# Attention inside a fused block: rows back through free columns of the score banks, keys split into high and low parts before their transposition

## The chip, the cores and the metric

One core of a Trainium2 chip runs the whole program: attention, a mixture of experts, and an MLP with layer norm. The metric is device time in microseconds, the median of several runs; less is better.

## What is computed

Four batches, eight heads, 576 positions, head size 64. Attention keeps the scores within `tau` of the row's maximum. Its output feeds a routing to 8 experts (512 to 1024 to 512), whose result feeds layer norm, a 512-2048-512 MLP and a residual sum. The part that matters here:

```python
scale = 1.0 / np.sqrt(q.shape[-1])
scores = scale * np.matmul(q, k.transpose(0, 1, 3, 2))
thresh = np.max(scores, axis=-1, keepdims=True) - tau
scores = np.where(scores >= thresh, scores, -1000000000.0)
scores = scores - np.max(scores, axis=-1, keepdims=True)
attn = np.exp(scores)
attn = attn / (np.sum(attn, axis=-1, keepdims=True) + 1e-09)
return np.matmul(attn, v).astype(np.float32)
```

The logits of the routing are `x @ w_gate` and `x @ w_local`, x being the rows of attention, 512 wide.

## The kernel before

Five engines run programs of their own, written out by hand, and wait for each other by counting semaphores. Only attention (the first 422 us) is touched by the change.

**Pairs, units, tiles.** The 32 heads go as 16 pairs `hp`. Pairs alternate between two sets of buffers, `par` 0 and 1. The 576 positions of a head are four blocks of 128 and a tail of 64. A *tile* is 128 query rows against all 576 keys; a pair has 9 of them (`NT`): tile 2u and 2u+1 are block u of head A and of head B, and tile 8 (`MIX`) holds the tails of both heads. Two tiles make a *unit* u = 0 to 3, tile 8 is unit 4 (64 rows).

**A tile's way.** TensorE scores it (`score_tile`, L722 and L723) into one of two buffers `scores[:, buf, half, 0:288]`, each of two PSUM banks of 512 columns, 288 of them used. VectorE negates it and takes the maximum (`maxima`, L1166, into `s_neg` and `negm`), GpSimd makes the threshold (`threshold`, L515), ScalarE the exponential (`exp_tile`, L987), VectorE the masked weights and their sum (`mask`, L1175). TensorE transposes the weights (`transpose_tile`, L734; for the second tile of a unit also a tail, L738, which waits for GpSimd's `tail_beside`, L556), and ScalarE copies them out (`take_transposes`, L994).

**A unit's way.** TensorE multiplies the transposed weights with the values into bank `pvo` (`value_product`, L756 and L759). ScalarE copies it to `o_sb` (`take_product`, L1000). TensorE brings it back into rows and multiplies with the routing weights in the same matmul (`rows_back`, L766, 146 columns), into other columns of `pvo`. VectorE scales these rows by the inverse sums into `x_pair` (`take_rows`, L1197; VectorE alone counts `s_x`). The next `value_product` waits for `s_x`, so `pvo` is in use until VectorE has the rows.

**Queries and keys as sums of two.** Scores are taken with float32r operands. Queries are split into high and low, q1T and q2T. `kT` stacks a head's keys: its high part in 64 partitions, its low part in the other 64. For this the raw queries and keys of the next pair are transposed by TensorE into bank `bankx` in three fills (`prepare`, L779; `PREP`): the keys (4 transposes) in step 0, the queries (4) in step 2, the tails (2) in step 4. ScalarE takes the high parts out (L1007, L1012, L1017, L1018), and VectorE the low parts as the bank minus the high part (`low_key`, L1204; `low_query`, L1208), one step later.

**The order.** Every engine goes through steps i = 0 to 8 of a pair. In step i TensorE scores tile i+2 (steps 7 and 8: tiles 0 and 1 of the next pair), transposes tile i-1 and runs the products of units 0, 1, 2 in steps 3, 5, 7, of unit 3 in step 0 and of unit 4 in step 2 of the next pair. `rows_back` stands one step behind its product (steps 4, 6, 8, 1, 3). VectorE in step i does maxima(i+1), then mask(i), and the rows in the same steps as `rows_back`; in step 3 they stand ahead of mask(3). Engines are strictly in order, so whoever waits holds up all behind it.

**SyncE's queue.** For each pair hp it issues in order: `load_heads` of queries and keys (L401, L404; six DMAs, after the buffers' last fills), `second_copy` of pair hp-1 (L419, L420: queries copied to the other 64 partitions, after ScalarE's high parts), `load_v` (L412, L415) and `store_pair` of pair hp-2 (L426, L428; three DMAs, after all five units of rows). Scores of a pair's tile 0 wait for the second copy (`s_dup`). The loop:

```python
for par in range(2):
    hp = g * 2 + par
    sp.wait_ge(s_xfull, (hp - 1) * len(PREP))
    load_heads(sp, q_h, q_raw, hp, par)
    load_heads(sp, k_h, k_raw, hp, par)
    second_copy(hp - 1, 1 - par)
    sp.wait_ge(s_pv, (hp - 1) * NU)
    load_v(hp, par)
    store_pair(hp - 2, par)
```

**GpSimd** also splits the first expert's weights during pairs 1 to 8, a piece of 256 columns per step (`first_piece`, L580 and L583), and later whole halves of 4096 columns (`split_half`, L620 and L622).

Of the kernel before, what the change touches and what calls it, by code (L numbers as in the profile page):

```python
# [14 lines left out]
F32 = mybir.dt.float32  # L15
# [14 lines left out]
def build(nc, q, k, v, tau, w_gate, w_local, w1, w2, g_ln, w_ch1, w_ch2, out):  # L30
# [44 lines left out]
    with keep:  # L75
# [13 lines left out]
        pool_ready = sb(keep, "pool_ready", [P, 1])  # L89
# [54 lines left out]
        sb(route, "slots_and_rows", [P, 4 * SET + 2 * D + 2 * PITCH + RING * D])  # L144
        id_wg = sb(route, "id_wg", [P, PPB, 2, XW])
# [103 lines left out]
        s_xfree = sem("s_xfree")  # L249
        s_scores = sem("s_scores")  # L250
# [84 lines left out]
        O_COLS, X_COLS = slice(0, P), slice(2 * P, 2 * P + 2 * XW)  # L335
# [54 lines left out]
        last_o, last_x = scores[:, 0, 0, :], scores[:, 0, 1, :]  # L390
# [17 lines left out]
        def _(sp):  # L408
# [8 lines left out]
            def second_copy(hp, par):  # L417
                sp.wait_ge(s_xhi, (hp + 1) * HI_STEPS)
# [35 lines left out]
            with sp.Fori(1, HP // 2) as g:  # L454
                for par in range(2):
                    hp = g * 2 + par
                    sp.wait_ge(s_xfull, (hp - 1) * len(PREP))
# [37 lines left out]
        def _(pool):  # L495
# [68 lines left out]
            def add_logits(hp, par):  # L564
# [3 lines left out]
                for h in range(2):  # L568
                    pool.wait_ge(s_lg, hp * 2 + h + 1)
                    pool.tensor_tensor(pool_ready[:, :], one[:, :], one[:, :], ALU.mult)  # L570
# [15 lines left out]
            def step(hp, par, splits, has_prev=True):  # L586
                for i in range(NT):
# [8 lines left out]
                    if has_prev and i == 5:  # L596
                        add_logits(hp - 1, 1 - par)

            step(0, 0, False, False)
# [15 lines left out]
            def split_half(s, slot, half):  # L615
# [3 lines left out]
                pool.tensor_tensor(pool_ready[:, :], one[:, :], one[:, :], ALU.mult)  # L619
# [81 lines left out]
        def _(pe):  # L701
            def score_tile(hp, i, par):
                n = hp * NT + i
                ge(pe, s_negm, n - 1)
                if i == 0:
                    pe.wait_ge(s_xfree, (hp + 1) * len(PREP))
# [4 lines left out]
                    else:  # L711
                        pe.wait_ge(s_dup[1], (hp // 2 + 1) * 32)
                buf = (par + i) % 2
# [27 lines left out]
            def value_product(hp, u, par, out):  # L741
# [3 lines left out]
                if out is pvo:  # L745
                    ge(pe, s_x, hp * NU + u)
# [16 lines left out]
            def rows_back(hp, u, o, out):  # L763

                pe.wait_ge(s_o, hp * NU + u + 1)
# [734 lines left out]
```

## Time and profile before

| | us |
|---|---|
| median of 3 runs | 1176.67 (1175.1 to 1178.06) |
| the profiled execution, its time | 1177.51 |
| its span, first to last instruction | 1175.7 |
| attention, to the last rows (L1197) | 421.7 |
| mean granted TensorE clock, share of full | 0.963 |

The page gives busy time by engine over the whole span. For a loop like this one, the timeline of one pair and the list of waits say more: the first shows which instruction stood still, the second who ended it.

### The profile page before, as it was taken

Reading aid. Unit: us, or ns where it says so; the run is one execution under the profiler, and the core shown is the slowest. Engines: PE = TensorE matmul, PEld = TensorE weight load, DVE = VectorE, ACT = ScalarE, POOL = GpSimd, SP = SyncE. Lnnn points to the kernel's source line nnn. Section 1 sums busy time; section 2 is a strip of 40 time slices with the busy share of each in tenths; the row PEclk is TensorE's granted clock in tenths of the full one; section 3 lists DMA queues with packets and bytes.
Section 4 is the critical chain, followed back from the end, with each engine's and each line's share of the span. In section 5 each row is a group of like instructions: output and inputs, shape, how many; then the busy total and the mean of one; then the engine's idle time right before and its main releaser. Section 6 shows DMA issues by size and latency. Waiting matters only on the chain.

```text
span 1175.7 us, 21158 instructions
## 1 busy us (share of the span) xinstructions
PE 1072.3 (91%) x6850; PEld 931.6 (79%) x6851; DVE 519.5 (44%) x1314; ACT 387.6 (33%) x726; POOL 466.1 (40%) x572
## 2 busy tenths in 40 slices
PE   6788788888877949999999999999999999999996
PEld 5677677777766837888888888798989989898995
DVE  7677776777777772223232233361322313131110
ACT  6556665666666641112111122230111102021110
POOL 4455554533333419488769996020101010010000
PEclk9889998998999868999999999999999999999999
DMA  8222222232222507946554645000101000010000
GB/s 220 57 61 50 50 56 55 66 73 52 50 50 60 175 23 235 356 148 198 177 180 155 218 145 177 28 28 18 37 9 46 1 29 26 18 36 9 18 1 27
DMA packets 111522, 100.36 MB, mean 85 GB/s; under 512 B 81728, under 2 KB 81728, under 8 KB 110976
## 3 DMA queue, kind: packets, MB, share of 16 engines
q1 hardware_dynamic: 98496, 71.01, 20.4%
q0 software_dynamic: 4880, 16.00, 4.4%
q10 hardware_dynamic: 8112, 12.89, 3.5%
q8 instruction: 21, 0.34, 0.1%
q14 instruction: 13, 0.11, 0.0%
HBM read 73.43 MB, written 22.03 MB: 81 GB/s over the span
## 4 chain that ended last, share of the span: by engine, by line
PE 75%; issue 7%; SPq 7%; ACT 4%; DVE 3%; DMA 2%; DVEq 0%; ACTq 0%; POOL 0%
PE scores L950 6%; PE scores L949 6%; PE scores L951 6%; PE scores L863 4%; PE scores L865 4%; PE ptr L863 4%; PE scores L864 4%; PE ptr L865 4%; PE ptr L864 4%; PE pvo L756 4%; PE ptr L734 3%; PE bankx L863 3%; PE pvo L863 3%; PE bankx L865 3%; PE pvo L865 3%
## 5 line engine op out<-in xcount | busy, mean ns | idle before, releaser
L692 POOL DMA_INDIRECT out<-xm x18 | 17.7, 985 | 356.7 <-DVE xm L1471 356.7
L515 POOL TENSOR_TENSOR thr<-tau_sb,negm 128x1 f32<-128x1 f32 x144 | 81.2, 564 | 164.7 <-DVE s_neg L1166 163.3
L987 ACT ACTIVATE e_sb<-s_neg,negm 128x576 f32<-128x576 f32 x144 | 111.9, 777 | 71.2 <-DVE s_neg L1166 71.0
L1139 ACT ACTIVATE hTc<-scores 128x384 fp32r<-128x384 f32 x96 | 46.9, 492 | 253.7 <-PE scores L951 248.7
L950 PE MATMUL scores<-xnT,w_hl 128*128 128x384 f32 x384 | 129.2, 337 | 0.0
L949 PE MATMUL scores<-xnT,w_hl 128*128 128x384 f32 x384 | 129.2, 336 | 0.0
L951 PE MATMUL scores<-xnT,w_hl 128*128 128x384 f32 x384 | 129.2, 336 | 0.0
L622 POOL TENSOR_TENSOR w_hl<-w_raw,w_hl 128x4096 fp32r<-128x4096 f32 x14 | 126.7, 9053 | 1.1
L722 PE MATMUL scores<-kT,q1T 128*128 128x288 f32 x320 | 109.2, 357 | 14.0 <-DMA q1T<-q1T 10.4
L1166 DVE TENSOR_SCALAR_CACHE_REDUCE s_neg<-scores 128x576 f32<-128x576 f32 x144 | 107.9, 749 | 10.4 <-PE scores L723 9.0
L1457 DVE SCALAR_TENSOR_TENSOR hTc<-scores,hTc 128x384 fp32r<-128x384 f32 x96 | 53.0, 555 | 127.1 <-ACT hTc L1139 127.0
L994 ACT COPY pT<-ptr 128x512 f32<-128x512 f32 (+1 forms) x144 | 91.7, 637 | 44.5 <-PE ptr L734 30.4
L1175 DVE SCALAR_TENSOR_TENSOR p_two<-s_neg,thr,e_sb 128x576 f32<-128x576 f32 x128 | 105.0, 820 | 2.0
L723 PE MATMUL scores<-kT,q2T 128*128 128x288 f32 x320 | 94.4, 310 | 0.0
L756 PE MATMUL pvo<-pT,v_raw 128*64 128x128 f32 x1264 | 89.9, 290 | 0.0
L734 PE MATMUL ptr<-ident,p_two 128*128 128x128 f32 x512 | 83.4, 288 | 5.9 <-ACT pT L994 5.3
L722 PEld LDWEIGHTS scores<-kT,q1T 128*128 128x128 f32 x320 | 64.4, 201 | 26.1 <-issue 11.4
L863 PE MATMUL scores<-w_hl,xT 128*128 x200 | 81.4, 407 | 2.5 <-DVE xT L1372 2.5
L756 PEld LDWEIGHTS pvo<-pT,v_raw 128*64 128x64 f32 x1264 | 71.0, 149 | 15.2 <-issue 15.2
L863 PE MATMUL ptr<-w_hl,hT 128*128 x200 | 80.9, 405 | 0.9 <-DVE hT L1430 0.9
L766 PE MATMUL pvo<-id_wg,o_sb 128*128 (+1 forms) x158 | 37.6, 322 | 46.8 <-ACT o_sb L1000 46.8
L865 PE MATMUL scores<-w_hl,xT 128*128 x200 | 79.3, 397 | 0.0
(226 smaller groups left out, 2304.9 us busy)
## 6 DMA issues: line engine op xcount, KB each, us to landing
w_raw<-in_moe_w SPq DMA_DIRECT2D x16, 2048.0 KB, 9.4
w_raw<-in_moe_w_ch SPq DMA_DIRECT2D x4, 2048.0 KB, 8.9
y_sorted<-y_sb ACTq DMA_DIRECT2D x25, 256.5 KB, 3.6
x_sorted<-ring SPq DMA_DIRECT2D x23, 256.0 KB, 5.4
xg<-x_sorted ACTq DMA_DIRECT2D x23, 256.0 KB, 5.7
q1T<-q1T SPq DMA_DIRECT2D x30, 144.0 KB, 2.4
q_raw<-in_q SPq DMA_DIRECT2D x32, 128.0 KB, 2.4
v_raw<-in_v SPq DMA_DIRECT2D x32, 128.0 KB, 2.4
```

Source lines behind the costliest of these rows:

```text
L622: pool.tensor_tensor(w_hl[:, slot, 1, c], w_raw[:, c], w_hl[:, slot, 0, c].bitcast(F32), ALU.subtract).then_inc(w_sp[half], 1)
L722: pe.matmul(o, q1T[:, par, c], kT[:, par, h, cols], start=(x == 0), stop=False)
L734: mm = pe.transpose(weights_out[:, c * P:(c + 1) * P], p[:, c * P:(c + 1) * P], ident[:, :])
L756: mm = pe.matmul(o, v_raw[:, par, c, h, :], weights[:, block[h] + c, cols[h]], start=(c == 0), stop=False)
L863: pe.matmul(o, hi, w_hi, start=first, stop=False)
L865: return pe.matmul(o, lo, w_hi, start=False, stop=last)
L949: pe.matmul(o, w_lo, xnT[:, 0, c, :], start=(c == 0), stop=False)
L950: pe.matmul(o, w_hi, xnT[:, 0, c, :], start=False, stop=False)
L951: mm = pe.matmul(o, w_hi, xnT[:, 1, c, :], start=False, stop=(c == KC - 1))
L987: act.activation(e_sb[:, (par + i) % 2, :], s_neg[:, i % 3, :], ACT.Exp, bias=negm[:, m:m + 1], scale=-1.0).then_inc(s_exp, 1)
L1166: dve.tensor_scalar(s_neg[:, i % 3, :].rearrange("p (a c) -> p a c", a=2), scores[:, (par + i) % 2, :, 0:HALF], -1.0, None, ALU.mult, ALU.min,
L1175: dve.scalar_tensor_tensor(p_of(i), s_neg[:, i % 3, :], thr[:, m:m + 1], e_sb[:, (par + i) % 2, :], ALU.is_le, ALU.mult, accum_out=rowsum[ ...
```

## The change

**Rows back.** `rows_back` writes to columns 288 to 433 of the second bank of a score buffer (`X_COLS`), which the scores don't use. It is issued right ahead of the scores of the tile that shares the buffer (`BACK`: unit 0 with tile 7 of its own pair; units 1, 2, 3, 4 with tiles 0, 2, 4, 5 of the next pair). VectorE takes the rows right behind that tile's maxima. The product of unit 4 moves from step 2 to step 1. `value_product` now waits only for ScalarE's copy (`s_o`) to use `pvo` again. `o_sb` is used in turn with two buffers, and the scores of the buffer's next tile wait for the rows as well (`buffer_free`).

**Keys.** GpSimd copies the raw keys of a pair to float32r and subtracts them from the raw ones, into `k_hl` in the order high A, low A, low B, high B (`split_keys`, 640 columns each), for pair hp+2 in step 7 of pair hp, and for pair 1 ahead of everything. TensorE transposes high and low together, so that the bank comes out as `kT` wants it and ScalarE alone takes it out. The fills are now the queries (4 transposes, step 0), keys A (4, step 2), keys B (4, step 3) and the tails (3, step 4): 15 instead of 10. VectorE's `low_key` is left for pair 0 only.

```diff
+            def split_keys(hp, par):
+                pool.wait_ge(s_qk[par], (hp // 2 + 1) * (16 * 6))
+                if not isinstance(hp, int) or hp > 1:
+                    pool.wait_ge(s_xfull, hp * FILLS)
+                pool.tensor_tensor(pool_ready[:, 1:2], one[:, :], one[:, :], ALU.mult)
+                pool.tensor_copy(k_hl[:, :, 0:4:3, :], k_raw[:, par, :, :, :]).then_inc(s_khi, 1)
+                pool.wait_ge(s_khi, hp)
+                pool.tensor_tensor(k_hl[:, :, 1:3, :], k_raw[:, par, :, :, :], k_hl[:, :, 0:4:3, :].bitcast(F32),
+                                   ALU.subtract).then_inc(s_khl, 1)
...
                     if has_prev and i == 5:
                         add_logits(hp - 1, 1 - par)
+                    if more_keys and i == 7:
+                        split_keys(hp + 2, par)
...
+            def buffer_free(hp, i):
+                ge(pe, s_negm, hp * NT + i - 1)
+                if i in (0, 2, 4, 6, 7):
+                    units = {0: 1, 2: 2, 4: 3, 6: 4, 7: 5}[i]
+                    if not isinstance(hp, int) or hp > 0:
+                        pe.wait_ge(s_x, (hp - 1) * NU + units)
...
             def score_tile(hp, i, par):
-                n = hp * NT + i
-                ge(pe, s_negm, n - 1)
+                buffer_free(hp, i)
                 if i == 0:
...
+                if i in BACK:
...
+                    back_beside(hp, i, par)
                 buf = (par + i) % 2
...
                 if out is pvo:
-                    ge(pe, s_x, hp * NU + u)
+                    ge(pe, s_o, hp * NU + u)
...
                 for i in range(NT):
                     if i < NT - 1:
                         maxima(hp, i + 1, par)
-                    elif has_prep:
-                        maxima(hp + 1, 0, 1 - par)
-                    if has_prev and i == 3:
-                        take_rows(hp - 1, NU - 1, 1 - par, pvo[:, X_COLS])
+                        if i + 1 in BACK:
+                            rows_beside(hp, i + 1, par)
+                    else:
+                        if has_prep:
+                            maxima(hp + 1, 0, 1 - par)
+                        rows_beside(hp + 1, 0, 1 - par)
                     mask(hp, i, par)
```

**In the built program.** TensorE, steps 2 to 3 of a pair, before: transposes of tile 1 (L734, L738), the product of unit 4 (64 columns), the fill with queries, and at once its `rows_back` (L766).

```order
L734 MATMUL ptr<-ident,p_two 128x128 [waits s_pt,s_prob]
L734 MATMUL ptr<-ident,p_two 128x128 x3
L737 ISA
L738 MATMUL ptr<-ident,p_two 128x128 [waits s_beside]
L756 MATMUL pvo<-pT,v_raw 64x64 [waits s_x,s_pt]
L756 MATMUL pvo<-pT,v_raw 64x64 x7
L759 MATMUL pvo<-pT,v_tail 64x64 x2
L368 REGISTER_ALU
L779 MATMUL bankx<-ident,q_raw 128x128 [waits s_xfree]
L779 MATMUL bankx<-ident,q_raw 128x128 x3
L766 MATMUL pvo<-id_wg,o_sb 128x146 [waits s_o]
```

The change, step 1: the product of unit 4 (L819, L822) waits for `s_o`, and the next unit's `rows_back` (L742) heads tile 4.

```order
L387 REGISTER_ALU [waits s_pt]
L819 MATMUL pvo<-pT,v_raw 64x64 [waits s_o]
L819 MATMUL pvo<-pT,v_raw 64x64 x7
L822 MATMUL pvo<-pT,v_tail 64x64 x2
L387 REGISTER_ALU
L742 MATMUL scores<-id_wg,o_sb 128x146 [waits s_o,s_x,s_negm]
```

And its steps 2 to 3: the first fill with split keys (L852) stands between, and unit 4's own `rows_back` heads tile 5.

```order
L840 REGISTER_ALU
L848 REGISTER_ALU [waits s_xfree]
L852 MATMUL bankx<-ident,k_hl 128x128 [waits s_khl]
L852 MATMUL bankx<-ident,k_hl 128x128 x3
L387 REGISTER_ALU
L742 MATMUL scores<-id_wg,o_sb 128x146 [waits s_o,s_negm]
```

Between the product and its `rows_back` there is now a score tile, another unit's `rows_back`, a set of transposes and a fill.

VectorE, steps 3 and 4, before: maxima(4), the rows of unit 4 (64 partitions), mask(3), the low queries (L1208), maxima(5).

```order
L1164 REGISTER_ALU
L1166 TENSOR_SCALAR s_neg,negm<-scores 128x576 [waits s_prob,s_scores]
L1197 TENSOR_TENSOR x_pair<-pvo,rinv 64x146 [waits s_rinv,s_back]
L1175 SCALAR_TENSOR_TENSOR p_two,rowsum<-s_neg,thr,e_sb 128x576 [waits s_tp,s_thr,s_exp]
L1213 REGISTER_ALU
L1208 SCALAR_TENSOR_TENSOR q2T<-bankx,q1T 64x512 [waits s_xhi]
L1213 REGISTER_ALU
L1208 SCALAR_TENSOR_TENSOR q2T<-bankx,q1T 64x512 [waits s_xhi]
L1164 REGISTER_ALU
L1166 TENSOR_SCALAR s_neg,negm<-scores 128x576 [waits s_prob,s_scores]
```

After:

```order
L1242 REGISTER_ALU
L1244 TENSOR_SCALAR s_neg,negm<-scores 128x576 [waits s_prob,s_scores]
L1270 REGISTER_ALU
L1275 TENSOR_TENSOR x_pair<-scores,rinv 128x146 [waits s_rinv,s_back]
L1253 SCALAR_TENSOR_TENSOR p_two,rowsum<-s_neg,thr,e_sb 128x576 [waits s_tp,s_thr,s_exp]
L1242 REGISTER_ALU
L1244 TENSOR_SCALAR s_neg,negm<-scores 128x576 [waits s_prob,s_scores]
L1275 TENSOR_TENSOR x_pair<-scores,rinv 64x146 [waits s_rinv,s_back]
L1253 SCALAR_TENSOR_TENSOR p_two,rowsum<-s_neg,thr,e_sb 128x576 [waits s_tp,s_thr,s_exp]
```

The rows of unit 4 are now behind maxima(5), with those of unit 3 behind maxima(4), and the low queries are gone from between (they are now in step 1, where the low keys were).

GpSimd, steps 7 and 8 in the pairs after the eighth, after: the split (L611, L612, L614) stands between threshold(7) and threshold(8) (L535).

```order
L535 TENSOR_TENSOR thr<-tau_sb,negm 128x1 [waits s_negm]
L608 ISA
L610 REGISTER_ALU [waits s_qk1]
L611 TENSOR_TENSOR pool_ready<-one 128x1 [waits s_xfull]
L612 CAST k_hl<-k_raw 128x5x2x64
L614 TENSOR_TENSOR k_hl<-k_raw,k_hl 128x5x128 [waits s_khi]
L534 REGISTER_ALU
L535 TENSOR_TENSOR thr<-tau_sb,negm 128x1 [waits s_negm]
L576 TENSOR_TENSOR p_two<-p_two,one 128x64 [waits s_tp,s_prob]
L582 TENSOR_SCALAR rsum<-rowsum 128x2
```

The split waits for all six loads of the pair (`s_qk`); threshold(8) and the tail copy of tile 7 (L576) are queued behind it.

## Rows read from the trace of the kernel before

**Rows 1.** The page, busy time (us), share of the span, instructions.

```profile
PE 1072.3 (91%) x6850; PEld 931.6 (79%) x6851; DVE 519.5 (44%) x1314; ACT 387.6 (33%) x726; POOL 466.1 (40%) x572
```

**Rows 2.** VectorE's timeline: start us, duration, engine, line, operation, count [idle before, releaser].

```profile
34.50 0.76 DVE L1166 TENSOR_SCALAR_CACHE_REDUCE s_neg<-scores 128x576 f32<-128x576 f32 x1 [3.06 <-PE scores L723]
...
216.13 0.75 DVE L1166 TENSOR_SCALAR_CACHE_REDUCE s_neg<-scores 128x576 f32<-128x576 f32 x1
...
218.84 0.31 DVE L1197 TENSOR_TENSOR x_pair<-pvo,rinv 128x146 f32<-128x146 f32 x1 [1.14 <-PE pvo L766]
...
224.12 0.31 DVE L1197 TENSOR_TENSOR x_pair<-pvo,rinv 128x146 f32<-128x146 f32 x1 [1.79 <-PE pvo L766]
...
229.99 0.30 DVE L1197 TENSOR_TENSOR x_pair<-pvo,rinv 64x146 f32<-64x146 f32 x1 [1.71 <-PE pvo L766]
...
230.95 1.39 DVE L1208 SCALAR_TENSOR_TENSOR q2T<-bankx,q1T 64x512 fp32r<-64x512 f32 x2
232.37 0.76 DVE L1166 TENSOR_SCALAR_CACHE_REDUCE s_neg<-scores 128x576 f32<-128x576 f32 x1
...
241.09 0.76 DVE L1166 TENSOR_SCALAR_CACHE_REDUCE s_neg<-scores 128x576 f32<-128x576 f32 x1 [0.75 <-PE scores L723]
...
395.73 0.75 DVE L1166 TENSOR_SCALAR_CACHE_REDUCE s_neg<-scores 128x576 f32<-128x576 f32 x1
```

**Rows 3.** Waits between 43 and 395 us: who for whom, us in total, times, longest.

```profile
DVE x_pair L1197 <- PE pvo L766: 80.4, 53, 2.4
...
PE pvo L766 <- ACT o_sb L1000: 46.2, 28, 2.7
...
PE scores L722 <- DMA q1T<-q1T: 6.7, 9, 1.6
```

**Rows 4.** SyncE's queue, timeline of its DMA issues.

```profile
230.64 0.99 SPq L426 DMA_DIRECT2D x_rows<-x_pair  x2
...
236.33 0.62 SPq L404 DMA_DIRECT2D k_raw<-in_k  x1
...
237.65 0.59 SPq L420 DMA_DIRECT2D q1T<-q1T  x1
```

**Rows 5.** The line of the second copy, L420: from issue to landing.

```profile
DMA to landing us min/median/max: 2.4/2.5/4.2
```

**Rows 6.** TensorE's weight loads, timeline.

```profile
215.97 0.85 PEld L756 LDWEIGHTS pvo<-pT,v_raw 128*64 128x64 f32 x16 [0.17 <-issue]
...
217.21 0.19 PEld L722 LDWEIGHTS scores<-kT,q1T 128*128 128x128 f32 x1 [0.17 <-issue]
...
217.72 0.49 PEld L734 LDWEIGHTS ptr<-ident,p_two 128*128 128x128 f32 x4
...
225.47 0.55 PEld L756 LDWEIGHTS pvo<-pT,v_raw 128*64 128x64 f32 x16 [0.17 <-issue]
...
226.21 0.42 PEld L779 LDWEIGHTS bankx<-ident,q_raw 128*128 128x128 f32 x4
```

**Rows 7.** ScalarE's timeline, the high parts of the queries.

```profile
227.94 1.21 ACT L1012 ACTIVATE q1T<-bankx 64x512 fp32r<-64x512 f32 x2
```

**Rows 8.** GpSimd's split of the expert weights, L620 and L622: ns min/median/max.

```profile
L620 POOL CAST w_hl<-w_raw x14: 3602/3610/3619, 498.5 to 711.6; 128x4096 fp32r<-128x4096 f32 x14
...
L622 POOL TENSOR_TENSOR w_hl<-w_raw,w_hl x14: 9032/9052/9075, 502.1 to 715.3; 128x4096 fp32r<-128x4096 f32 x14
```

**Rows 9.** DMA issues, KB each, median us from issue to landing.

```profile
k_raw<-in_k SPq DMA_DIRECT2D x15, 32.0 KB, 2.3
```

**Rows 10.** Stretches A:B: its us, busy time of each engine, granted clock, DMA share.

```profile
98.50:101.90 3.40, 0.69 (x5) 0.46 (x5) 1.98 (x7) 2.93 (x6) 1.57 (x3) 1.00 0.38 87
101.90:105.30 3.40, 3.40 (x22) 3.06 (x23) 2.86 (x6) 0.98 (x2) 1.12 (x3) 0.50 0.32 75
136.00:139.40 3.40, 1.85 (x20) 1.50 (x20) 2.47 (x9) 1.83 (x3) 1.74 (x4) 1.00 0.33 77
```

**Rows 11.** Waits between 395 and 425 us.

```profile
DVE x_pair L1197 <- PE pvo L766: 8.1, 7, 3.1
```

More of the change, by code:

```diff
@@ L777, in prepare @@
                     parts = [(j * P, {"k": k_raw, "q": q_raw}[use], j) for j in range(NJ - 1)]
-                for at, raw, j in parts:
-                    mm = pe.transpose(bank[:, at:at + P], raw[:, par, j, :, :].rearrange("p h d -> p (h d)"), ident[:, :])
+                for x, (at, raw, j) in enumerate(parts):
+                    mm = pe.transpose(first_bank[use][:, at:at + P], raw[:, 0, j, :, :].rearrange("p h d -> p (h d)"), ident[:, :])
+                    if x == len(parts) - 1 or use == "k" and x == 0:
+                        mm.then_inc(s_xfull, 1)
+            def prepare(hp, use, par):
+                pe.wait_ge(s_xfree, filled(hp, use))
+                q_block = [q_raw[:, par, j, :, :] for j in range(NJ)]
+                if use == "q":
+                    pe.wait_ge(s_qk[par], (hp // 2 + 1) * (16 * 6))
+                    parts = q_block[0:NJ - 1]
+                elif use == "tails":
+                    parts = [k_hl[:, NJ - 1, 0:2, :].bitcast(F32), k_hl[:, NJ - 1, 2:4, :].bitcast(F32), q_block[NJ - 1]]
+                else:
+                    pe.wait_ge(s_khl, hp + 1)
+                    h = ["keys A", "keys B"].index(use)
+                    parts = [k_hl[:, j, h * 2:h * 2 + 2, :].bitcast(F32) for j in range(NJ - 1)]
+                for x, part in enumerate(parts):
+                    mm = pe.transpose(bankx[:, x * P:(x + 1) * P], part.rearrange("p h d -> p (h d)"), ident[:, :])
                 mm.then_inc(s_xfull, 1)
@@ L800, in step @@
                 for i in range(NT):
-                    if has_prev and i == 3:
-                        rows_back(hp - 1, NU - 1, o_sb[:, 0, :], pvo[:, X_COLS])
                     if i + 2 < NT:
@@ new lines, in high @@
+            def high(hp, use, par):
+                act.wait_ge(s_xfull, filled(hp, use) + 1)
+                if use == "q":
+                    for rows, body, tail in HEADS:
+                        act.activation(q1T[rows, par, body], bankx[rows, :], ACT.Copy, scale=SCALE).then_inc(s_xhi, 1)
+                elif use == "tails":
+                    for h in range(2):
+                        act.copy(kT[:, par, h, BODY:S], bankx[:, TAILS[h]])
+                    for rows, body, tail in HEADS:
+                        act.activation(q1T[rows, par, tail], bankx[rows, TAILS[2]], ACT.Copy, scale=SCALE).then_inc(s_xhi, 1)
+                else:
+                    act.copy(kT[:, par, ["keys A", "keys B"].index(use), 0:BODY], bankx[:, :]).then_inc(s_xfree, 1)
@@ L1023, in _ @@
             act.wait_ge(s_zero, 5)
[L1024 to L1027 removed]
+            first_highs()
+            act.wait_ge(s_xhi, q_highs(1))
             act.copy(q1T[B_ROWS, 0, 0:S], q1T[A_ROWS, 0, 0:S]).then_inc(s_first, 1)
@@ L1050, in step @@
                         if has_prep and i == SLOT[use]:
-                            for h in range(2):
-                                high(hp + 1, use, 1 - par, bankx, h)
+                            high(hp + 1, use, 1 - par)
             exp_tile(0, 0, 0)
```

201 lines of the change are left out of this document (117 added, 84 removed).

## The prediction

> **What bounds the kernel now.** The page comes first: TensorE is busy for 91% of the span [rows 1], but that is an average over stages. The change touches attention alone (the first 422 us), so the rest counts as unchanged. In attention the 16 head pairs form a loop. I call a *turn* the time from one pair's first maxima (L1166, tile 0) to the next pair's. Pair 1 starts at 34.50 and pair 15 at 395.73 [rows 2]: 14 turns in 361.2 us, 25.80 each.
>
> The waits between 43 and 395 us say what opens the gaps [rows 3]: VectorE waits 80.4 us for `rows_back` (L766), TensorE 46.2 us for ScalarE's copy `o_sb`. That is one serial chain per unit of work: product, `o_sb`, `rows_back`, `x_pair`, each queued directly behind the last. A third, smaller wait looks harmless: TensorE waits 6.7 us for a DMA, `q1T<-q1T`.
>
> The turn that starts at 216.13 shows how these waits fit [rows 2]. It has two parts.
>
> Part one runs from maxima(0), 216.13, to the end of the last unit's rows (L1197 with 64 partitions), 229.99 + 0.30 = 230.29: 14.16 us. In it VectorE stands still 1.14, 1.79 and 1.71 us for `rows_back`.
>
> Part two is not arithmetic at all. SyncE waits for those rows, then issues in order three stores (from 230.64), six loads (the last at 236.33) and the two copies of the next pair's queries, the last at 237.65 [rows 4]. It lands 2.5 us later [rows 5], at 240.15, 9.86 us after the rows. Only then may TensorE score the next pair's tile 0, and maxima(0) follows at 241.09, 0.94 later. Part two is 10.80, and 14.16 + 10.80 = 24.96 is the turn of this pair. So **the queue of SyncE closes the loop**, and shortening steps outside part one is worth nothing.
>
> **The change, part by part.**
>
> *Rows back in the score banks.* `rows_back` gets columns of its own in a score bank and stands a step or more farther behind its product (for the last unit the product moves a step earlier instead), so neither TensorE nor VectorE meets it while ScalarE still empties `pvo`. In part one 1.14 + 1.79 + 1.71 = 4.64 us of VectorE's waits go. But the last unit's rows move too: they stood behind maxima(4), now they stand behind maxima(5). Maxima(5) now starts at 232.37, which is 16.24 after maxima(0) [rows 2].
>
> *Low keys.* VectorE loses two 64x512 and two 64x64 subtractions. Within part one the two big query operations take the place of the key operations, and the 1.39 us of queries between mask(3) and maxima(5) (row at 230.95) go. VectorE alone could then start maxima(5) at 16.24 - 4.64 - 1.39 = 10.2.
>
> *TensorE becomes what part one waits for.* From the landing of the copies to the end of scores(5) it must issue, by starts of its weight loads [rows 6]: six score tiles at 0.51 (217.21 to 217.72) = 3.1; four `rows_back` at 0.30 = 1.2; five groups of transposes at 0.46 and three tail transposes at 0.11 = 2.6; two long products at 1.24 with their issue gap (215.97 to 217.21) = 2.5; a short one at 0.74 (225.47 to 226.21); two fills of `bankx` at 0.42 = 0.8; about six more issue gaps at 0.17 = 1.0. Sum 12.0. Maxima(0) comes 0.94 + 0.30 after the landing (one `rows_back` now stands ahead of scores(0)), which leaves 10.8. I add 0.7 because the short product needs `pvo` emptied, and ScalarE does that only behind the two query copies of 1.21 us [rows 7], which now sit one step earlier. Maxima(5) starts at 11.5; its 0.76 and the rows' 0.30 give part one 12.6, against 14.16.
>
> *Part two* keeps its nine DMAs ahead of the second copy and gains 0.30 for that `rows_back`, less overlap: 11.05. The turn at full clock is 12.6 + 11.05 = 23.65, 1.3 under the 24.96 of the same kind.
>
> *Five more transposes per pair* (15 against 10: keys B and one more of the tails) cost 5 x 0.11 = 0.55 us of TensorE. All five stand behind scores(5), beside part two, where TensorE waits for the DMA anyway: 0. If part two ever shrinks, they come back as path.
>
> *GpSimd's split* is a new wait chain. In step 7 it waits for the keys two pairs ahead, copies 640 elements and subtracts 640. By the rows for 4096 [rows 8] that is 0.56 + 1.41; with 0.5 for the small operation ahead and the gaps, 2.5 us. These keys are SyncE's sixth load (236.33 [rows 4]) and land after 2.3 us [rows 9], 8.34 us after the rows; the split ends at 10.9. Queued behind it are threshold(8), wanted by mask(8), and the tail copy for transposes(7). Mask(8) is due behind maxima(0) and one set of rows: 11.05 + 0.76 + 0.30 = 12.1. The split is hidden with 1.2 us to spare. Nearest rows for a price if it weren't: from 0 to the 2.5 us itself per turn. I take 0. In the first eight pairs an earlier piece of the expert weights ends long before the keys land.
>
> *ScalarE* makes eight evacuations per pair as before, over more partitions; I take 0, bound by the unchanged 512 columns of a row, at worst one row, 0.6 us, and outside part one.
>
> *The clock.* Granted clock moves between its two levels. From 98.5 to 101.9 TensorE did 0.69 us of work, waiting for `o_sb`; the next stretch ran at 0.50, 1.2 GHz [rows 10]. The change takes out exactly that pause, 2.7 us at its longest [rows 3]. It leaves another: TensorE should be done with step 6 about 2.3 us before the copies land, where it waited 1 to 1.6 us until now. If the clock falls there, the slow stretch hits the start of part one, where TensorE has no slack any more. Real turns are 25.80 - 24.96 = 0.84 above the undisturbed one. I take 1.05 for after, within 0 (it never falls) and 2.0 (it falls every turn and takes both the 0.5 of a slow scores(0) and 1.5 of the work behind). That gives 24.7.
>
> **The sum.** 14 turns x (25.80 - 24.7) = 15.4. Pair 15 has no preparation; at the end VectorE waits 8.1 us for rows, 3.1 of them behind the last tile [rows 11]. Of the other 5.0 I take 1.0 as gain, as TensorE's work fills the rest. Pair 0: GpSimd now splits pair 1's keys ahead of its first threshold, some 0 to 1 us, hidden by the 3.06 us that VectorE waits at 34.50 [rows 2]: 0. Gain 16.4 against the profiled execution's 1177.5 (span 1175.7): 1161.1. The median of the three runs, 1176.7, lies 0.8 lower; I give 1161.
>
> **The rivals.**
>
> A, *the forecast*: 1153 to 1169, with the clock term between 0.5 and 1.6.
>
> B, *the clock stays up*. For it: the one pause that a fall can be seen to follow is taken out. Turn 23.65: 14 x 2.15 + 1 = 31, 1146.
>
> C, *the wait moves*. `rows_back` for the last unit now stands ahead of scores(5), and the split ahead of threshold(8). Each works only if ScalarE's `o_sb`, or the keys, arrive early enough. Being late by 1.1 us more than counted in either place eats the gain; for the split that means 1.2 + 1.1 = 2.3 us of stretching. Against it: one whole step of slack for `o_sb`. Time 1176.
>
> D, *slower: part one runs at half clock*. Place: TensorE between scores(0) and scores(5). If two slow stretches like the one at 101.9 [rows 10] follow each pause, 6.8 us together, they do 3.4 us of work less: maxima(5) at 14.9, turn 14.9 + 0.76 + 0.30 + 11.05 + 0.5 = 27.5, 14 x 1.7 = 24 longer, 1200. It decides from maxima(5) at 13.7 on, since 13.7 + 1.06 + 11.05 = 25.8. For it: the rows move behind one more maxima, so the loop through SyncE is longer by construction. Against it: the stretch from 136.0, with the pause for the DMA and 1.85 us of work, was followed by full clock [rows 10]. One of the two pauses shown was followed by a fall and one wasn't, so D gets some 0.13, a fall in each turn being needed.
>
> The Trainium skill, page "TensorE: Matmul & The Clock Gate", section "Part 4: PE-mode transpose", says that a transpose doesn't count as busy in the way that keeps TensorE at full clock. It speaks for D: the change puts five more transposes in front of the pause, and if they count as idle, the clock falls in every turn and the time is that of D, 1200. The trace neither shows nor excludes it.
>
> **How the numbers follow.** A 0.62, B 0.16, C 0.09, D 0.13. This kernel's measurement tells 0.3% (3.5 us) from no change. Faster by more: A and B, 0.78. Same: C, 0.09. Slower: D, 0.13. The range reaches from B to C, 1147 to 1177, and leaves out D and a little of B.
>
> **What would show it.** Right: VectorE's wait `x_pair <- L766` near nothing; maxima(5) of a middle pair 11 to 12 us after maxima(0); last rows to landing still 9.9; the largest single wait of a turn is `q1T<-q1T` before scores(0), on TensorE 2 to 3 us; threshold(8) done before maxima(0) ends. Wrong: maxima(5) beyond 13.7 (D), or idle time of VectorE put down to GpSimd's `thr` (C), or turns near 23.6 with a clock of 1.00 throughout (B). A change outside attention would break the whole frame.

## The result and the profile after

The changed kernel takes 1170.02 us (median of 7 runs, 1168.11 to 1172.79); the kernel before took 1177.94 us on the same chip (7 runs, 1172.66 to 1178.37). The ratio is 0.9946, 95% interval 0.9927 to 0.9964: faster by 7.9 us, where 16.4 were forecast. The time lies in the range given, the gain is just under half of the forecast. The profiled execution took 1168.11 us, 9.4 less than that of the kernel before; its span is 1166.2 us.

The page: TensorE's share hardly moves, and VectorE has 26.6 us less to do than in [rows 1].

```profile
PE 1073.6 (92%) x6925; PEld 939.9 (81%) x6926; DVE 492.9 (42%) x1254; ACT 383.7 (33%) x726; POOL 474.7 (41%) x617
```

The waits between 43 and 390 us (who for whom, us in total, times, longest) answer to [rows 3]:

```profile
DVE s_neg L1244 <- PE scores L786: 85.3, 51, 4.4
...
PEld scores L742 <- DMA q1T<-q1T: 40.6, 13, 3.8
PE scores L742 <- DMA q1T<-q1T: 37.5, 13, 3.6
```

VectorE's 80.4 us for `rows_back` are gone. What stands there instead is 85.3 us for scores, and behind the longest of these waits the small one of before: TensorE now waits 37.5 us for the copies of the queries, 13 times, where it waited 6.7.

VectorE's timeline of the turn that starts at 186.74 (pair 7) answers to [rows 2]; L1244 are the maxima, L1275 the rows:

```profile
186.74 0.76 DVE L1244 TENSOR_SCALAR_CACHE_REDUCE s_neg<-scores 128x576 f32<-128x576 f32 x1 [3.08 <-PE scores L786]
...
198.24 0.75 DVE L1244 TENSOR_SCALAR_CACHE_REDUCE s_neg<-scores 128x576 f32<-128x576 f32 x1
...
198.92 0.30 DVE L1275 TENSOR_TENSOR x_pair<-scores,rinv 64x146 f32<-64x146 f32 x1
...
210.89 0.76 DVE L1244 TENSOR_SCALAR_CACHE_REDUCE s_neg<-scores 128x576 f32<-128x576 f32 x1 [3.55 <-PE scores L786]
```

Maxima(5) starts 11.50 after maxima(0), and part one ends at 199.22, 12.48 after it. SyncE's queue behind these rows, as in [rows 4], with its landing as in [rows 5]:

```profile
199.65 0.99 SPq L445 DMA_DIRECT2D x_rows<-x_pair  x2
...
205.06 0.62 SPq L423 DMA_DIRECT2D k_raw<-in_k  x1
...
206.40 0.60 SPq L439 DMA_DIRECT2D q1T<-q1T  x1
```

```profile
DMA to landing us min/median/max: 2.4/2.5/3.8
```

And TensorE's weight loads meanwhile:

```profile
205.78 0.14 PEld L801 LDWEIGHTS ptr<-ident,p_two 128*128 128x128 f32 x1
208.92 0.50 PEld L742 LDWEIGHTS scores<-id_wg,o_sb 128*128 128x128 f32 x2 [3.00 <-DMA q1T<-q1T]
209.33 0.34 PEld L785 LDWEIGHTS scores<-kT,q1T 128*128 128x128 f32 x1
```

The copies land 9.70 after the rows. Up to here all is as forecast. But TensorE stood still for 3.00 us, not 2.3, and what it then does takes 0.34 us a load where [rows 6] have 0.19: it runs at half clock. Maxima(0) comes 1.97 after the landing instead of 0.94.

Stretches A:B (its us, busy time of PE, PEld, DVE, ACT, POOL with counts, granted clock, DMA share, GB/s) show the two kinds of turn:

```profile
180.90:184.30 3.40, 1.77 (x13) 1.53 (x13) 2.46 (x8) 2.31 (x4) 1.54 (x4) 1.00 0.64 145
184.30:187.70 3.40, 2.15 (x24) 1.99 (x26) 0.96 (x4) 0.59 (x1) 2.93 (x7) 1.00 0.19 47
205.10:208.50 3.40, 1.06 (x9) 0.82 (x8) 2.23 (x7) 1.63 (x3) 1.05 (x4) 1.00 0.75 173
208.50:211.90 3.40, 2.98 (x14) 2.63 (x16) 1.01 (x4) 0.27 (x1) 2.23 (x5) 0.50 0.00 0
```

The pause that ends at 185.55 (3.12 us by the weight loads) was followed by full clock (2.4 GHz), the one that ends at 208.92 (3.00 us) by 0.50 (1.2 GHz), for 6.8 us. A stretch doesn't begin just at the end of its pause; this one begins 0.4 us ahead of it. Of the 13 pauses ahead of pairs 2 to 14, 2.7 to 3.6 us long, 10 were followed by such a stretch of 3.4 or 6.8 us. In all, TensorE spends 54.6 us between pairs 1 and 15 at half clock, against 53.7 in the kernel before. The amount is the same, the place isn't: before, the stretches followed the pause for `o_sb`, at the end of part one [rows 10], and covered the start of part two; now they cover scores(0) and the start of part one. There, a turn behind a stretch of 6.8 us reaches maxima(1) at 4.4 instead of 2.4 and ends part one at 14.5 to 14.7 instead of 12.5; behind one of 3.4 us it ends at 13.4 to 13.7.

GpSimd's split, in the same turn:

```profile
207.50 0.19 POOL L611 TENSOR_TENSOR pool_ready<-one 128x1 f32<-128x1 f32 x1 [2.27 <-DMA k_raw<-in_k]
207.63 0.72 POOL L612 CAST k_hl<-k_raw 128x640 fp32r<-128x640 f32 x1
208.43 1.53 POOL L614 TENSOR_TENSOR k_hl<-k_raw,k_hl 128x640 fp32r<-128x640 f32 x1
209.92 0.19 POOL L535 TENSOR_TENSOR thr<-tau_sb,negm 128x1 f32<-128x1 f32 x1
```

The keys are there 8.3 us after the rows and the split takes 2.46; threshold(8) is done before maxima(0) starts. It is hidden.

Where the gain came from, by the profiled executions (in sum 9.6 us of span):

| | forecast | measured |
| --- | --- | --- |
| turns 1 to 13 | 13 x 1.1 = 14.3 | 334.82 - 329.03 = 5.8 |
| turn 14 | 1.1 | 26.41 - 21.81 = 4.6 |
| pair 15, to its last rows | 1.0 | 25.94 - 26.76 = -0.8 |
| pair 0, and all behind attention | 0 | 0.3 - 0.3 = 0.0 |

### The profile page after: what moved, and what is told of

It is laid out like the page before. It is cut to its first block, busy times and chain, and to the rows that moved or that the text cites. A ratio compares the mean times of both kernels' runs of the same rounds, so it can differ in the third digit from the quotient of the medians.

```text
span 1166.2 us, 21515 instructions
## 1 busy us (share of the span) xinstructions
PE 1073.6 (92%) x6925; PEld 939.9 (81%) x6926; DVE 492.9 (42%) x1254; ACT 383.7 (33%) x726; POOL 474.7 (41%) x617
## 3 DMA queue, kind: packets, MB, share of 16 engines
q1 hardware_dynamic: 98496, 71.01, 20.6%
## 4 chain that ended last, share of the span: by engine, by line
PE 73%; SPq 8%; issue 7%; DVE 5%; DMA 3%; POOL 2%; ACT 1%; DVEq 0%; POOLq 0%; ACTq 0%
PE scores L1021 6%; PE scores L1023 6%; PE scores L1022 6%; PE scores L935 4%; PE scores L937 4%; PE ptr L935 4%; PE scores L936 4%; PE ptr L937 4%; PE ptr L936 4%; SPq L420 3%; PE pvo L819 3%; PE bankx L935 3%; PE pvo L935 3%; PE bankx L937 3%; PE pvo L937 3%
## 5 line engine op out<-in xcount | busy, mean ns | idle before, releaser
L729 POOL DMA_INDIRECT out<-xm x18 | 17.7, 984 | 356.7 <-DVE xm L1570 356.7
L1244 DVE TENSOR_SCALAR_CACHE_REDUCE s_neg<-scores 128x576 f32<-128x576 f32 x144 | 108.2, 751 | 97.9 <-PE scores L786 97.0
L819 PE MATMUL pvo<-pT,v_raw 128*64 128x128 f32 x1264 | 88.7, 287 | 9.3 <-ACT o_sb L1073 9.3
L535 POOL TENSOR_TENSOR thr<-tau_sb,negm 128x1 f32<-128x1 f32 x144 | 52.4, 364 | 105.4 <-DVE s_neg L1244 102.9
L819 PEld LDWEIGHTS pvo<-pT,v_raw 128*64 128x64 f32 x1264 | 70.4, 148 | 25.0 <-issue 19.1
L935 PE MATMUL scores<-w_hl,xT 128*128 x200 | 81.4, 407 | 2.5 <-DVE xT L1471 2.5
L935 PE MATMUL ptr<-w_hl,hT 128*128 x200 | 80.9, 404 | 0.9 <-DVE hT L1529 0.9
L937 PE MATMUL scores<-w_hl,xT 128*128 x200 | 79.4, 397 | 0.0
L936 PE MATMUL scores<-w_hl,xT 128*128 x200 | 79.1, 396 | 0.0
L937 PE MATMUL ptr<-w_hl,hT 128*128 x200 | 78.4, 392 | 0.0
```

Of the source, the lines that this page charges most:

```text
L819: mm = pe.matmul(o, v_raw[:, par, c, h, :], weights[:, block[h] + c, cols[h]], start=(c == 0), stop=False)
L935: pe.matmul(o, hi, w_hi, start=first, stop=False)
L936: pe.matmul(o, hi, w_lo, start=False, stop=False)
L937: return pe.matmul(o, lo, w_hi, start=False, stop=last)
L1244: dve.tensor_scalar(s_neg[:, i % 3, :].rearrange("p (a c) -> p a c", a=2), scores[:, (par + i) % 2, :, 0:HALF], -1.0, None, ALU.mult, ALU.min,
```

## The experiments

The theory: the two parts do what they were said to do, and the missing gain is the clock after the pause for the copies, a pause that SyncE's queue makes. "Mean turn" is that of turns 3 to 13, by the starts of maxima(0); it is 25.52 for the kernel before and 25.08 for the changed one. All times are medians, with the ratio to the kernel before on the same chip.

| kernel | us | ratio, 95% | mean turn | half clock, pairs 1 to 15 |
| --- | --- | --- | --- | --- |
| changed | 1170.0 | 0.9946 (0.9927-0.9964) | 25.08 | 54.6 |
| changed, 18 products in the pause | 1148.5 | 0.9763 (0.9744-0.9781) | 23.52 | 3.4 |
| changed, 22 transposes in it | 1147.6 | 0.9760 (0.9742-0.9778) | 23.52 | 0.0 |
| changed, 9 products in it | 1152.2 | 0.9777 (0.9754-0.9801) | 23.95 | 13.6 |
| before, 20 products in its own pause | 1178.2 | 1.0003 (0.9990-1.0016) | 25.38 | 10.2 |
| rows back alone | 1196.5 | 1.0162 (1.0147-1.0177) | 27.28 | 92.0 |
| rows back alone, 30 products | 1168.2 | 0.9935 (0.9917-0.9954) | 25.06 | 0.0 |
| keys alone | 1165.2 | 0.9906 (0.9891-0.9921) | 24.82 | 23.6 |
| copies first: before | 1159.7 | 0.9865 (0.9841-0.9890) | 24.17 | 13.7 |
| copies first: keys alone | 1151.9 | 0.9785 (0.9766-0.9805) | 24.08 | 17.7 |
| copies first: changed | 1110.3 | 0.9436 (0.9423-0.9448) | 20.79 | 2.6 |
| copies first: rows back alone | 1101.6 | 0.9368 (0.9351-0.9386) | 20.14 | 3.3 |
| the last, and copies first at the start | 1096.6 | 0.9316 (0.9297-0.9335) | 20.14 | 0.0 |

### The clock: TensorE kept busy in the pause

```
                if i == 0:
                    pe.wait_ge(s_xfree, (hp + 1) * FILLS)
+                   if not isinstance(hp, int) or hp > 0:
+                       for _ in range(18):
+                           pe.matmul(bankx[:, 0:HALF], q1T[:, 1 - par, 0:P], kT[:, 1 - par, 0, 0:HALF], start=True, stop=True)
```

> The changed kernel with 18 more products of 128x288 (some 2.4 us of TensorE at full clock, their result is never read) in its pause of 2.7 to 3.0 us ahead of scores(0), before it waits for the copies. They do no useful work and are there for the clock alone. Theory 1 (the half-clock stretches begin because of that pause, and they are the 0.8 to 1.7 us per turn that the sum missed): no half-clock stretch between pairs 3 and 14, turns of 23.6 to 24.1 instead of 25.3, so 14 to 20 us less than the changed kernel, 1150 to 1157. Rival 1 (the clock falls for something else): the stretches stay, and the products cost their own overhang, 1170 to 1185. Rival 2 (the clock is up, but something else sets the turn): no stretch, turns above 24.6.

And the same with `for _ in range(22): pe.transpose(bankx[:, 0:P], q1T[:, 1 - par, 0:P].bitcast(F32), ident[:, :])`:

> The same pause filled with 22 transposes of 128x128 in place of products, again some 2.4 us of TensorE whose result is never read. Theory 1 (what matters is that TensorE isn't idle, a transpose counts like a product): as the run with products, 1150 to 1157. Rival, by the Trainium skill's page on TensorE and its clock gate, section on PE-mode transposes: they count as idle, so the stretches stay as in the changed kernel or grow, 1168 to 1190.

Measured: 1148.5 and 1147.6, both just below the range of theory 1. The stretch from 43 to 390 us of the changed kernel, of the one with products, and of the one with transposes:

```profile
43.00:390.00 347.00, 299.35 (x2861) 264.77 (x2862) 239.35 (x712) 217.61 (x433) 172.59 (x420) 0.93 0.27 65
```

```profile
43.00:390.00 347.00, 327.22 (x3295) 293.05 (x3295) 251.83 (x750) 229.92 (x455) 179.53 (x441) 1.00 0.29 71
```

```profile
43.00:390.00 347.00, 328.53 (x3367) 294.14 (x3362) 250.68 (x749) 228.62 (x452) 179.36 (x440) 1.00 0.29 71
```

Work that nobody needs makes the kernel 22 us faster: the granted clock is 1.00 instead of 0.93, and a turn is 23.52 instead of 25.08. TensorE's timeline with the transposes, which leave 0.71 us of the pause:

```profile
220.20 2.43 PEld L768 LDWEIGHTS bankx<-ident,q1T 128*128 128x128 f32 x22
223.34 0.30 PEld L742 LDWEIGHTS scores<-id_wg,o_sb 128*128 128x128 f32 x2 [0.71 <-DMA q1T<-q1T]
```

So the clock term of the changed kernel is 25.08 - 23.52 = 1.56 us a turn. Transposes keep the clock up as well as products do. The rule of the Trainium skill, page "TensorE: Matmul & The Clock Gate", section "Part 4: PE-mode transpose", that a transpose doesn't count as busy in that way, had been a reason for the slower rival; for the transposes of this kernel the runs contradict it, and the measurement decides.

Half of the products:

> The changed kernel with 9 products of 128x288 (1.2 us) in place of 18 in its pause ahead of scores(0), so that 1.5 to 1.8 us of it stay. Theory 1 (the longer the pause, the more often a fall follows; pauses of 1.7 to 1.84 us in the run with the keys alone were followed by a stretch of 3.4 us in 5 of 14 turns): a few short stretches, turns of 23.7 to 24.4, 1148 to 1160. Rival (any pause of over 1 us is followed by a fall): stretches in each turn, 1163 to 1173.

Measured 1152.2. From pair 4 to 14 the pauses that are left are 1.5 to 1.7 us long, and 2 of the 11 were followed by a stretch of 3.4 us; those turns took 24.9 and 25.0, the others up to turn 13 23.4 to 23.7. How often a fall followed a pause of TensorE (lengths by its matmuls), one place in each kernel:

| pause, us | where | followed by half clock |
| --- | --- | --- |
| 4.8 to 5.2 | rows back alone | 13 of 13 |
| 2.7 to 3.6 | changed | 10 of 13 |
| 2.6 to 2.7 | before, for `o_sb` | 11 of 14 |
| 2.6 to 2.7 | before with the copies first, for `o_sb` | 2 of 14 |
| 1.7 to 1.8 | keys alone, for `o_sb` | 5 of 14 |
| 1.7 to 1.9 | keys alone with the copies first, for `o_sb` | 4 of 14 |
| 1.5 to 1.7 | 9 products | 2 of 11 |
| up to 0.8 | 18 products, 22 transposes, from pair 4 on | 0 of 22 |

In the changed kernel, with its pause filled in part or in full, a longer pause was followed by a fall more often. But the length alone doesn't decide: the same pause of the kernel before, 2.6 to 2.7 us, was followed by one 11 times of 14, and 2 times of 14 once SyncE's order (below) was turned. What else decides is open.

The kernel before, with its own pause filled, in front of the last unit's `rows_back`:

```
                    if has_prev and i == 3:
+                       ge(pe, s_negm, hp * NT + 4)
+                       for _ in range(20):
+                           pe.matmul(scores[:, (par + 5) % 2, 1, HALF:BANK], q1T[:, par, 0:P], kT[:, par, 0, 0:BANK - HALF],
+                                     start=True, stop=True)
                        rows_back(hp - 1, NU - 1, o_sb[:, 0, :], pvo[:, X_COLS])
```

> The kernel before with 20 products of 128x224 (some 2.1 us of TensorE, never read) in its own pause of 2.6 to 2.7 us, where TensorE waits for o_sb ahead of the last unit's rows_back. Theory 1 (its half-clock stretches follow that pause, and cost it what the turns of 25.2 to 26.4 have over the undisturbed 24.96): turns of 24.9 to 25.1, no or few stretches, 1163 to 1170. So the changed kernel with its pause filled (1148) would stand to this as the forecast put the undisturbed turns, 24.96 to 23.65: 14 x 1.3 + 1 = 19 us apart. Rival (its clock hardly costs it, TensorE having slack there): within 5 us of the kernel before, 1172 or more.

Measured 1178.2, no gain. From pair 4 on there is no stretch left:

```profile
117.61:370.58 252.97, 224.83 (x2212) 194.85 (x2211) 190.44 (x551) 161.16 (x310) 114.15 (x271) 1.00 0.25 58
```

The kernel's time is the rival's, and so is the price. Turns 4 to 13 take 25.30 on average, against 25.56 in the kernel before: with its half clock gone a turn is 0.26 us shorter. (In the kernel as a whole that is lost again, mostly since turns 1 to 3 are 3.4 us longer in sum than before. They begin behind pauses of 2.4 to 4.2 us for the copies, with half clock behind these.)

25.30 is also what an undisturbed turn of the kernel before takes, and not the 24.96 of the prediction. TensorE's scores(0) at both ends of the turn of 216.13:

```profile
214.80 0.40 PE L722 MATMUL scores<-kT,q1T 128*128 128x288 f32 x1 [0.35 <-DMA q1T<-q1T]
240.15 0.40 PE L722 MATMUL scores<-kT,q1T 128*128 128x288 f32 x1 [1.57 <-DMA q1T<-q1T]
```

From one landing of the copies to the next the turn takes 25.35 (25.33 to 25.35 in the three turns of this kind). The 24.96 went from maxima(0) to maxima(0), and the first of these came 1.33 behind its scores(0), as VectorE was still at work, the second 0.94. The two lines also show why half clock is cheap here. It falls into part two, which SyncE's queue bounds: at full clock TensorE has 1.57 us to spare before the copies land, and behind a stretch of half clock 0 to 0.35. So about 54 us of half clock cost this kernel 0.2 to 0.3 us a turn, and the changed kernel 1.56. With both pauses filled the two kernels are 30 us apart. It is the other half of the answer: the same amount of half clock was cheap before and is dear now.

### The parts apart

Rows back alone: the changed kernel with `PREP = ["k", "q", "tails"]` in slots 0, 2, 4 and the kernel before's `prepare`, `high` and `low`, without `split_keys`.

> Only the first part of the change: rows_back in the score banks; keys are prepared as in the kernel before, with their low parts subtracted on VectorE from the bank. Theory 1 (part one is bound by TensorE once the o_sb waits are gone, the rest by SyncE's queue): maxima(5) at 11.3 to 12.5 us, turns as of the changed kernel within 0.4 us, so 1165 to 1177, about all of the small gain is here. Rival (VectorE binds part one, so that the two parts help only together): maxima(5) later than 13, and a time within 3 us of the kernel before.

Measured 1196.5, slower than the kernel before: the time lies outside both ranges, though maxima(5) at 14.4 to 14.5 is where the rival had it. VectorE and TensorE in the turn that starts at 226.58, then three stretches:

```profile
239.65 1.39 DVE L1241 SCALAR_TENSOR_TENSOR q2T<-bankx,q1T 64x512 fp32r<-64x512 f32 x2
241.07 0.76 DVE L1199 TENSOR_SCALAR_CACHE_REDUCE s_neg<-scores 128x576 f32<-128x576 f32 x1
```

```profile
252.02 0.50 PEld L718 LDWEIGHTS scores<-id_wg,o_sb 128*128 128x128 f32 x2 [5.23 <-DMA q1T<-q1T]
```

```profile
226.58:250.10 23.52, 19.67 (x195) 17.18 (x193) 18.66 (x55) 16.14 (x31) 13.81 (x31) 0.94 0.22 50
250.10:256.90 6.80, 4.87 (x30) 4.26 (x30) 1.80 (x6) 0.59 (x1) 0.71 (x3) 0.50 0.18 45
256.90:277.40 20.50, 16.87 (x173) 14.87 (x171) 16.85 (x49) 15.56 (x30) 6.95 (x20) 1.00 0.26 58
```

The two query subtractions stand between maxima(4) and maxima(5), the rows behind them, and so the whole of SyncE's queue is later by as much while TensorE is long done: it waits 5 us, and every turn has its 6.8 us of half clock. These are nearly the numbers of the prediction's slower rival (maxima(5) at 14.9, turns of 27.5, 1200), in a kernel with half of the change.

> The first part of the change alone (rows_back in the score banks, keys as before), with 30 products of 128x288 (4.0 us) in its pause of 5.0 us ahead of scores(0). Alone it took 1196.5 with 6.8 us of half clock in every turn. Theory 1 (that loss is the clock after the pause): no half clock, turns of 24.3 to 25.3 instead of 27.3, 1155 to 1170. Rival (its place behind maxima(5) and the two query subtractions cost the time by themselves): turns stay above 26, 1180 to 1197.

Measured 1168.2, mean turn 25.06, maxima(5) at 12.9 to 13.0. With its pause filled the first part alone is no longer slow: 2.2 of its 27.28 us a turn were the clock. But part one still takes 14.0 to 14.1, and the turn is close to the undisturbed one of the kernel before (25.3). 12.5 for part one needs the queries out of that place, which is what the second part does.

Keys alone: the kernel before with `split_keys` and the changed kernel's `prepare`, `high` and `low`.

> Only the second part: GpSimd splits the keys, both parts come stacked through TensorE; rows_back stays in pvo directly behind ScalarE's copy. Theory 1 (the chain product, o_sb, rows_back, x_pair sets part one, and VectorE's low keys only fill its waits): VectorE's waits for rows_back grow by what it no longer does, part one stays at 14.0 to 14.7, and the time is 1173 to 1181. Rival (VectorE's time binds): part one shorter by 1 us, turns by 0.7 to 1, 1163 to 1168.

Measured 1165.2; theory 1 is wrong, the rival's time came, though not by its reason. VectorE and TensorE still wait for each other (43 to 390 us):

```profile
DVE x_pair L1251 <- PE pvo L799: 89.7, 66, 3.6
PE pvo L799 <- ACT o_sb L1049: 34.4, 28, 1.8
```

VectorE's wait grew, as theory 1 said. But ScalarE's two query copies of 1.2 us [rows 7] no longer stand ahead of the last unit's `o_sb`: TensorE's longest wait for it falls from 2.7 to 1.8, part one ends at 12.4 to 13.8 from pair 3 on, and only 5 of 14 pauses are followed by a fall.

### SyncE's queue

```
+            def load_pair(hp, par):
+                ...
+                load_heads(sp, q_h, q_raw, hp, par)
+                load_heads(sp, k_h, k_raw, hp, par)
+            def rest(hp, par):
+                sp.wait_ge(s_pv, (hp - 1) * NU)
+                load_v(hp, par)
+                second_copy(hp, par)
+                store_pair(hp - 2, par)
+            load_pair(2, 0)
+            second_copy(1, 1)
+            with sp.Fori(1, HP // 2 - 1) as g:
+                for par in range(2):
+                    load_pair(g * 2 + par + 1, 1 - par)
+                    rest(g * 2 + par, par)
+            ...
```

The waits inside `load_pair` are those of the loop that it replaces. The loads go ahead of the values, a pair earlier, and the copies ahead of the stores.

> The changed kernel with SyncE's order alone turned: the loads of the pair after next are issued a pair earlier, and the two copies of the next pair's queries stand ahead of the three stores, so nothing but the queries themselves holds them back. Theory 1 (SyncE's queue closes the loop and hides most of the change): the copies are issued some 16.3 us after maxima(0), right behind ScalarE's tail copies, and land at about 19.3, when TensorE is just done with step 6; the pause of 3.0 us before scores(0) goes and with it the falls of the clock; a turn is 20.4 to 21.3 us instead of 25.06, so 14 x 4.2 = 59 us less than the changed kernel, 1105 to 1118. Rival 1 (the clock falls whatever pauses there are): the copies land as early, but slow stretches stay and eat a good part; turns 22 to 23.5, 1130 to 1150. Rival 2 (the queue is not what holds the loop): under 5 us of difference.

Measured 1110.3, theory 1 in its numbers. SyncE's queue and TensorE in the turn that starts at 183.19:

```profile
199.69 0.50 SPq L438 DMA_DIRECT2D q1T<-q1T  x1
200.23 0.60 SPq L439 DMA_DIRECT2D q1T<-q1T  x1
201.20 1.01 SPq L445 DMA_DIRECT2D x_rows<-x_pair  x2
```

```profile
202.54 0.14 PEld L810 LDWEIGHTS ptr<-ident,p_two 128*128 128x128 f32 x1
202.73 0.30 PEld L751 LDWEIGHTS scores<-id_wg,o_sb 128*128 128x128 f32 x2
```

The second copy is issued 17.0 us after maxima(0) instead of 19.7, and lands as TensorE is done with step 6. From pair 2 on there is no half clock, and from 80 to 320 us TensorE waits for nothing but `o_sb`, 0.7 us a turn: its own work is the turn. Of the 59.7 us against the changed kernel, 22.4 are what filling the pause gave; the other 37.3 are waiting that is gone.

> The kernel before with the same turn of SyncE's order. Its TensorE pauses only 1.79 us before scores(0) in the turn at 216.13, and the waits for rows_back in part one stay. Theory 1: a turn is shorter by 1.0 to 1.8 us, 14 x 1.5 = 21, so 1150 to 1163; and the difference between this and the changed kernel in the same order (some 45 us) is what the change is worth when the queue doesn't hide it. Rival 1 (clock): the falls follow the pauses for o_sb, which stay; the same time as theory 1. Rival 2 (the queue is not what holds the loop): within 5 us of the kernel before.

> The first part of the change alone, in SyncE's turned order (copies ahead of stores, loads a pair earlier). Theory 1 (without the queue, what is left is VectorE's and TensorE's own work, and the first part alone takes the waits for rows_back): turns of 21.3 to 22.5 at full clock, 1122 to 1140, against 1160 for the kernel before and 1110 for the whole change in that order. Rival (half clock stays without the pause): 1150 or more.

> The second part of the change alone (keys split on GpSimd), in SyncE's turned order; it completes the square before 1160, first part alone 1102, both 1110, all in that order. Theory 1 (in that order the chain product, o_sb, rows_back, x_pair or TensorE's own work sets the turn; the second part costs TensorE five transposes, 0.58 us a turn, and takes VectorE's key subtractions and one step of ScalarE's queries out of the chain): turns of 22.3 to 23.5, 1140 to 1155. Rival (the second part costs its transposes here too, and gives nothing back): 1160 to 1170.

Measured 1159.7, 1101.6 and 1151.9. The kernel before gains what theory 1 said; but the falls didn't stay with the pauses for `o_sb`, as rival 1 had it: the pauses are as long as before, and half clock fell from 53.7 us to 13.7. Rows back alone does better than its 1122: TensorE waits 0.64 us a turn for `o_sb` and for nothing else, and its turn of 20.14 is its own work. With the keys alone the time is in theory 1's range and the turn isn't: 24.08 where 22.3 to 23.5 were expected, against 24.17 for the kernel before, and the profiled executions are 2.1 us apart (spans of 1153.2 and 1151.1), the medians 7.8, as the kernel before in this order scatters from 1155.0 to 1164.4. So what the second part gives here without the first is 2 to 8 us. In this order the whole change is worth 49 us over the kernel before, where in the old order it was worth 8. And the second part, needed in the old order, now costs 8.7 us. TensorE's weight loads into `bankx` in one turn, rows back alone and then the whole change (lines by shape and operand):

```profile
L821 PEld LDWEIGHTS bankx<-ident,q_raw 128*128 128x128 f32 x5 | 0.6, 141 | 0.0
...
L821 PEld LDWEIGHTS bankx<-ident,k_raw 128*128 128x128 f32 x5 | 0.6, 140 | 0.2 <-issue 0.2
```

```profile
L861 PEld LDWEIGHTS bankx<-ident,k_hl 128*128 128x128 f32 x10 | 1.1, 142 | 0.2 <-issue 0.2
...
L861 PEld LDWEIGHTS bankx<-ident,q_raw 128*128 128x128 f32 x5 | 0.6, 141 | 0.2 <-issue 0.2
```

Fifteen against ten: 0.55 us of TensorE and a gap, of the 0.65 by which the turns differ. The prediction had them at 0 as long as the copies are waited for, and as path once they aren't.

> The first part alone in SyncE's turned order (1101.6), and in the first turn the copies of pair 1's queries are issued ahead of pair 2's six loads, not behind them. There TensorE waits 4.4 us for the copies, and a half-clock stretch of 6.8 us follows. Theory: the copies are issued some 2.5 us earlier, the pause shrinks to under 2 us, the stretch goes, the first turn is 22.1 - 2.5 and pair 1's turn 20.2 instead of 22.25: 4 to 5 us less, 1096 to 1099. Rival (the loads ahead of it in the queue are still landing, so the copies land no earlier): under 1.5 us of gain.

The edit puts `second_copy(1, 1)` ahead of `load_pair(2, 0)`. Measured 1096.6: the pause in the first turn is 2.0 us instead of 4.4, the stretch behind it is gone, and the turns of pairs 0 and 1 take 18.9 and 20.6 instead of 22.1 and 22.3. This is the fastest version, 6.8% under the kernel before and 73 us under the changed one.

## Why the prediction was half right

- *SyncE's queue closes the loop*: right, and by more than said. With its order turned, the changed kernel is 60 us faster (22 of them by way of the clock) and the kernel before 17.
- *Part one 12.6, maxima(5) at 11.5*: measured 12.48 and 11.50 in the turn at full clock. From the last rows to the landing of the copies 9.86 became 9.70. The undisturbed turn of 23.65 was measured as 23.52 with the pause filled; in the changed kernel itself the three turns that begin at full clock take 23.4 to 23.7 from landing to landing. The 0.7 for the short product held too: TensorE waits 0.6 to 0.7 there.
- *The undisturbed turn before, 24.96*: misread by 0.4, as it begins with a late maxima(0); it is 25.3. So the change took 1.8 us from the undisturbed turn, not 1.3. Alone this would have made the gain larger than forecast.
- *The split of 2.5 us, hidden; ScalarE and the five transposes at 0*: as forecast. The case with the wait moved didn't come.
- *The clock, 1.05 a turn*: **this is the step that failed**, a term of the sum that was mis-sized. It is 1.56 in turns 3 to 13. And the 0.84 that was put against it, for the kernel before, was mostly something else: 0.38 of it is the misread turn, 0.28 comes from turns 1, 2 and 14, and what is left for the clock is 0.18. The undisturbed turn got shorter by 25.34 - 23.52 = 1.82, and the clock took back 1.56 - 0.18 = 1.38, where 1.05 - 0.84 = 0.21 were counted: 0.44 are left of the 1.1 forecast. The pause had been put at 2.3; it is 2.7 to 3.6, and 10 of 13 were followed by a fall. The prediction named the place ("where TensorE has no slack any more"), but took a middle value between 0 and 2.0, and it charged the kernel before for half clock in a place where TensorE had slack.
- *The case with the clock up, 1146*: it is what the changed kernel takes when the pause is filled, 1147.6.
- *The slower case, half clock in each turn*: its mechanism was at work in 10 turns of 13, but with part one ending at 13.4 to 14.7, not with maxima(5) at 14.9; so it took the gain and didn't go below it. In the kernel with rows back alone its numbers nearly came: 14.4 to 14.5, 27.28 and 1196.5.
- *The end*: turn 14 gave 4.6, where the prediction counted it like the others. SyncE has no loads ahead of the last copies, so in neither kernel does TensorE wait for them, and the change shows without the queue. Pair 15 lost 0.8 instead of gaining 1.0: for 0.6 of it, its drain, from the first transposes behind the last scores to the last rows, is 8.1 us instead of 7.5, with one more `rows_back` between the last two products. The two misses together are 1.7 us in favour, and hid a part of the clock's.

## What to carry to other kernels

When a change takes waits out of a loop, find what else closes the loop and look at the queue of DMA issues first: here the order of the transfers on one queue was worth over seven times the change. Price a pause of TensorE by what stands behind it, not by its length: the same 54 us of half clock cost 0.2 to 0.3 us a turn in a place with slack and 1.6 in front of the step that bounds. Read an undisturbed turn between two events of the same kind, here from landing to landing, as a turn that begins late looks too short. And when the bound moves, price the parts again: the one that paid while the queue was the bound was the one to leave out afterwards.

## What was not expected of the hardware

Idle time of TensorE has a price of its own: 22 useless transposes of 0.11 us each, or 18 useless products, took 22 us off. Pauses of equal length, 2.76 us in the changed kernel, were followed by half clock in one turn (the one before pair 8) and not in another (before pair 12), and the pauses for `o_sb` of the kernel before, all 2.6 to 2.7 us, 11 times of 14 in one order of SyncE's queue and 2 times of 14 in the other. In the kernel with rows back alone the turn settled at 27.28 us with one stretch of 6.8 us in each.
